# Dense experts: low parts between the PSUM sums, copies on single GpSimd sums, a split cast

**Trace summary.** The page is one execution under the profiler, slowest core; times in us unless marked ns, Lnnn a source line. Parts: engine busy times, 40 slices in busy tenths (PEclk is TensorE's granted clock), DMA queues, the critical chain, the costliest instruction groups (busy, mean ns, idle before and its releaser), DMA issues.

```text
span 1333.3 us, 31280 instructions
## 1 busy us (share of the span) xinstructions
PE 1288.8 (97%) x12075; PEld 1010.0 (76%) x12075; DVE 951.2 (71%) x1540; ACT 762.4 (57%) x1429; POOL 710.2 (53%) x859
## 2 busy tenths in 40 slices
PE   7999999999999999999999999999999999998997
PEld 3766767785478888888888888888888886556675
DVE  6999999666666777676677676767655654568984
ACT  6999999763255554555455455555534474226672
POOL 4666687633546767767675776777544500121211
PEclk9999999999999999999999999999999999999999
DMA  7454541012444341433434233323400122467940
GB/s 180 123 134 104 129 111 48 1 49 71 123 171 143 104 147 57 145 99 119 144 103 159 74 113 111 99 82 88 159 1 17 59 101 80 178 207 268 348 177 21
DMA packets 128740, 154.83 MB, mean 116 GB/s; under 512 B 9296, under 2 KB 88696, under 8 KB 128608
## 3 DMA queue, kind: packets, MB, share of 16 engines
q1 hardware_dynamic: 126144, 149.63, 36.5%
q0 software_dynamic: 2240, 3.35, 0.7%
q10 hardware_dynamic: 224, 0.02, 0.0%
HBM read 115.59 MB, written 39.36 MB: 116 GB/s over the span
## 4 chain that ended last, share of the span: by engine, by line
PE 70%; DVE 10%; ACT 9%; POOL 6%; issue 3%; DMA 1%; ACTq 0%; SPq 0%; POOLq 0%; DVEq 0%
PE ps L2130 8%; PE ps L2131 7%; PE ps L2132 7%; PE ps L2071 6%; PE ps L2073 6%; PE ps L2072 6%; PE ps L1972 5%; PE ps L2047 5%; PE ps L2050 5%; PE ps L2051 5%; DVE h_ring L1556 3%; PE ps L1960 2%; POOL parts L868 2%; PE ps L1962 2%; ACT parts L1107 2%
## 5 line engine op out<-in xcount | busy, mean ns | idle before, releaser
L2071 PE MATMUL ps<-x,w 128*128 128x256 f16 x1344 | 366.5, 273 | 8.0 <-ACT parts L1137 4.3
L2073 PE MATMUL ps<-x,w 128*128 128x256 f16 x1344 | 366.3, 273 | 0.0
L2072 PE MATMUL ps<-x,w 128*128 128x256 f16 x1344 | 366.3, 273 | 0.0
L2130 PE MATMUL ps<-w_seven,h_ring 128*128 128x256 f16 x1008 | 275.1, 273 | 7.4 <-DVE h_ring L1556 6.8
L2132 PE MATMUL ps<-w_seven,h_ring 128*128 128x256 f16 x1008 | 274.8, 273 | 0.0
L2131 PE MATMUL ps<-w_seven,h_ring 128*128 128x256 f16 x1008 | 274.8, 273 | 0.0
L2071 PEld LDWEIGHTS ps<-x,w 128*128 128x128 f16 x1344 | 131.2, 98 | 40.9 <-issue 12.0
L2073 PEld LDWEIGHTS ps<-x,w 128*128 128x128 f16 x1344 | 131.4, 98 | 15.3
L2072 PEld LDWEIGHTS ps<-x,w 128*128 128x128 f16 x1344 | 131.4, 98 | 14.3
L863 POOL TENSOR_TENSOR parts<-parts 128x256 f32<-128x256 f32 x72 | 62.6, 870 | 137.7 <-ACT parts L1116 137.7
L2130 PEld LDWEIGHTS ps<-w_seven,h_ring 128*128 128x128 f16 x1008 | 98.5, 98 | 27.3 <-DVE h_ring L1556 12.0
(11 more groups left out here) (265 smaller groups left out, 3182.1 us busy)
## 6 DMA issues: line engine op xcount, KB each, us to landing
w_ready<-w_out SPq DMA_DIRECT2D x48, 448.0 KB, 4.5
w_seven<-w_ready SPq DMA_DIRECT2D x42, 512.0 KB, 5.1
w_parts<-w1a SPq DMA_DIRECT2D x128, 128.0 KB, 2.7
w_parts<-w2a SPq DMA_DIRECT2D x48, 256.0 KB, 2.9
w_in<-w1b SPq DMA_DIRECT2D x4, 2048.0 KB, 9.8
w_in<-w2b SPq DMA_DIRECT2D x4, 2048.0 KB, 9.7
w_in_b<-w1b SPq DMA_DIRECT2D x4, 2048.0 KB, 10.6
w_in_b<-w2b SPq DMA_DIRECT2D x4, 2048.0 KB, 10.3
```

The costliest lines, as they stand in the source:

```text
L2071: pe.matmul(acc, w_hi, x_hi, start=(opens and kt == 0), stop=False, skip_group_check=not opens)
L2072: pe.matmul(acc, w_hi, x_lo, start=False, stop=False, skip_group_check=not opens)
L2073: last = pe.matmul(acc, w_lo, x_hi, start=False, stop=(kt == 1), skip_group_check=not opens)
L2130: pe.matmul(acc[:, p, :], a_hi, b_hi, start=begins, stop=False, skip_group_check=True)
```

**Old kernel.**

- median of 3 runs: 1336.66 us (1336.52 to 1339.96)
- the profiled execution: span from its first to its last instruction: 1333.3 us
- the profiled execution: its own time: not recorded beside its span; the span is 3.4 us below the median
- TensorE matmul busy: 1288.8 us, 97%
- VectorE, ScalarE, GpSimd busy: 951.2, 762.4, 710.2 us (71, 57, 53%)
- mean granted TensorE clock: 0.995
- chain that ended last: PE 70%, DVE 10%, ACT 9%, POOL 6%, issue 3%

**Task.**

```python
def _moe_ref(x, w_gate, w1, w2):
    N, D = x.shape                 # 1536, 512
    ...                            # P: gates from x @ w_gate, 8 rounds of normalising
    out = np.zeros((N, D), dtype=np.float32)
    for e in range(E):             # 8 experts, F = 1024
        h = np.maximum(x @ w1[e], 0.0)
        ye = h @ w2[e]
        out += P[:, e:e + 1] * ye
    return out.astype(np.float32)
```

**Change tried.** In the group ahead of a batch's second products (`before_seven`), VectorE makes the own low parts (slots 0 to 2) of the group before it between its two sums out of PSUM, and the low parts of the sums later. ScalarE's copy of product 7 waits for the first GpSimd sum of two groups earlier and its copy into slot 1 for all four, where the former waited for all four before. ScalarE reads the first bank before the high cast of the group before, but for `before_seven`. The cast of a second-weight block is split into slots 0 to 3 and 4 to 6; in the group after a batch, the second part comes after the read of the first bank, and VectorE's subtraction waits for both.

```diff
                 yield "group", g
             yield "plain", E - 1
+        def before_seven(g):
+
+            return g % FQ == 0 and FIRST_SEVEN + FQ <= g <= LAST_SEVEN
+
         def group_tiles(group):
             return range(GROUP_END[group - 1] if group else 0, GROUP_END[group])
...
                 act.activation(w7[:, i, 0, :, kt, :], w1_parts[kt][:, :, :], ACT.Copy, scale=W_SCALE
                                ).then_inc(w1_hi_ready, 1)
-            def w2_part(e, u):
+            def w2_part(e, u, slots=(slice(0, 4), slice(4, NP))):
                 unit = w2_unit(e, u)
                 act.wait_ge(w2_summed, 4 * unit + 4)
                 reached(act, w2_stored, 32 * unit)
-                act.activation(w2_out[:, 0, :, :], w2_parts[:, :, :], ACT.Copy, scale=W_SCALE).then_inc(w2_hi_ready, 1)
+                for some in slots:
+                    act.activation(w2_out[:, 0, some, :], w2_parts[:, some, :], ACT.Copy, scale=W_SCALE
+                                   ).then_inc(w2_hi_ready, 1)
             def take_later_x(t):
                 if t == QT:
...
                 act.wait_ge(products_done, product_count(g, 7))
                 reached(act, h_lo, g - 1)
                 if is_seven(g - 2):
-                    act.wait_ge(h_summed, 4 * seven_index(g - 2) + 4)
+                    act.wait_ge(h_summed, 4 * seven_index(g - 2) + 1)
                 act.activation(parts[g % 2][:, 2, :], f_bank[1], ACT.Copy).then_inc(p7_kept, 1)
             def rectify_both(g):
...
             def keep_u2(g):
                 act.wait_ge(products_done, product_count(g, 6))
+                if is_seven(g - 2):
+                    act.wait_ge(h_summed, 4 * seven_index(g - 2) + 4)
                 act.activation(parts[g % 2][:, 1, :], f_bank[2], ACT.Copy).then_inc(u2_kept, 1)
             def h_high(g):
...
                 act.wait_ge(products_done, product_count(g, 5))
                 act.activation(f_bank[3], f_bank[2], ACT.Copy).then_inc(c_seeded, 1)
-            def group(g, left, kept=lambda: None, before_third=lambda: None):
+            def group(g, left, kept=lambda: None, before_third=lambda: None, left_first=False):
                 seed_second(g)
                 keep_p7(g)
...
                     rectify_both(left)
                     take_c12(left)
                 keep_u2(g)
-                if left is not None:
+                if left is not None and left_first:
                     h_high(left)
                 take_c11(g)
+                if left is not None and not left_first:
+                    h_high(left)
                 if g < GE:
                     for t in TURNED_LATER.get(g, ()):
                         take_later_x(t)
...
                 reached(act, s12_added, 2 * m)
                 act.activation(s_bank[3], s_bank[2], ACT.Copy).then_inc(sc_seeded, 1)
-            def prepare_second(n):
+            def prepare_second(n, some):
                 ahead, batch = n // NB + 1, n % NB
                 if batch < 2 and ahead < E - 1:
-                    w2_part(ahead, 2 * batch + 1)
+                    w2_part(ahead, 2 * batch + 1, (some,))
             def first_preparations():
...
                     in_seven = NB <= n < NB * (E - 1)
                     last_w1 = in_seven and n % NB == 2
                     if in_seven and place == 0:
-                        group(k, left, lambda: prepare_second(n),
-                              (lambda: w1_part(n // NB + 1, 3, 0)) if last_w1 else lambda: None)
+                        group(k, left, lambda: prepare_second(n, slice(0, 4)),
+                              (lambda: w1_part(n // NB + 1, 3, 0)) if last_w1 else
+                              lambda: prepare_second(n, slice(4, NP)))
                     elif last_w1 and place == 1:
                         group(k, left, lambda: w1_part(n // NB + 1, 3, 1))
                     else:
-                        group(k, left)
+                        group(k, left, left_first=before_seven(k))
                     left = k
                 elif kind == "seven":
                     seven(k, left)
...
                                          ).then_inc(w1_lo_ready, 1)
             def w2_part(e, u):
-                dve.wait_ge(w2_hi_ready, w2_unit(e, u) + 1)
+                dve.wait_ge(w2_hi_ready, 2 * w2_unit(e, u) + 2)
                 dve.scalar_tensor_tensor(out=w2_out[:, 1, :, :], in0=w2_parts[:, :, :], scalar=W_SCALE,
                                          in1=w2_out[:, 0, :, :], op0=ALU.mult, op1=ALU.subtract
                                          ).then_inc(w2_lo_ready, 1)
...
                 dve.tensor_reduce(column_sum[:, :], Pm[:, :, :].rearrange("p t e -> p e t"),
                                   AX.X, ALU.add).then_inc(columns_in, 1)
-            def h_low(g):
+            def h_low_own(g):
                 part = parts[g % 2]
                 dve.wait_ge(h_hi, g + 1)
...
                     dve.scalar_tensor_tensor(out=low[:, 1, :, :], in0=part[:, 0:4, :], scalar=0.0,
                                              in1=low[:, 0, :, :], op0=ALU.max, op1=ALU.subtract).then_inc(h_lo, 1)
                     return
-                n, ring = seven_index(g), g % RING_H
+                ring = g % RING_H
                 dve.tensor_tensor(h_ring[:, ring, 1, 0:3, :], part[:, 0:3, :], h_ring[:, ring, 0, 0:3, :], ALU.subtract
                                   ).then_inc(h_lo, 1)
+
+            def h_low_sums(g):
+
+                if not is_seven(g):
+                    return
+                n, ring, part = seven_index(g), g % RING_H, parts[g % 2]
                 dve.wait_ge(h_summed, 4 * n + 4)
                 dve.tensor_copy(h_ring[:, ring, 0, 3:NP, :], part[:, 3:NP, :]).then_inc(sums_hi, 1)
                 dve.wait_ge(sums_hi, n + 1)
                 dve.tensor_tensor(h_ring[:, ring, 1, 3:NP, :], part[:, 3:NP, :], h_ring[:, ring, 0, 3:NP, :],
                                   ALU.subtract).then_inc(sums_lo, 1)
-            def group(g, todo, extra=lambda: None):
+            def h_low(g):
+
+                h_low_own(g)
+                h_low_sums(g)
+
+            def group(g, todo, extra=lambda: None, own_now=None):
                 for earlier in todo:
                     h_low(earlier)
...
                 dve.wait_ge(u2_kept, g + 1)
                 dve.tensor_tensor(parts[g % 2][:, 1, :], f_bank[1], parts[g % 2][:, 1, :], ALU.add
                                   ).then_inc(c21_ready, 1)
+                if own_now is not None:
+                    h_low_own(own_now)
                 dve.wait_ge(p7_kept, g + 1)
                 dve.wait_ge(c_seeded, g + 1)
                 dve.tensor_tensor(parts[g % 2][:, 2, :], f_bank[2], parts[g % 2][:, 2, :], ALU.add
...
                 m, e, tiles = n - NB, n // NB, FQ * (n % NB)
                 ahead, batch = e + 1, n % NB
-                for g in todo[:-1]:
-                    h_low(g)
+                h_low_sums(todo[0])
                 if batch == 2:
                     quarter(ahead, 1)
                 elif ahead < E - 1:
                     w2_part(ahead, 2 * batch)
-                h_low(todo[-1])
+                h_low(todo[1])
                 dve.wait_ge(seven_done, seven_count(n, 2))
                 for p in range(2):
                     add_gated(e, tiles + 2 * p, slice(0, XH), s_pairs[0][:, p, :], s11_added)
...
                     if last_w1 and place == 1:
                         w1_part(n // NB + 1, 3, 1)
                     ready = [g for g in todo if g < k - 1]
-                    group(k, ready, lambda: expert_step(k))
+                    group(k, ready, lambda: expert_step(k), k - 1 if before_seven(k) else None)
                     todo = [g for g in todo if g >= k - 1] + [k]
                     if last_w1 and place == 0:
                         w1_part(n // NB + 1, 3, 0)
```

**Effect.** Change in run time: +1.7%.

The changed kernel takes 1359.9 us (median of 4 runs, 1357.98 to 1364.43) against 1336.64 us (median of 4 runs, one more than above): a ratio of 1.0172, 95% interval 1.0149 to 1.0195, so it is slower by 23.3 us. The profiled execution spans 1356.2 us where the one of before spans 1333.3 us, at nearly the same mean granted clock (0.996 and 0.995).

What follows compares the result with a forecast made beforehand. TensorE was taken to set the time through the dense experts, streaming almost without a gap. 1336.7 + 29 us lost - 18 us won gave about 1347 us, range 1337 to 1354 us.

Steps and rivals of the forecast that it cites:

- 29 us lost to the split cast: Group after a batch: the sum that frees bank 1 comes late, so TensorE stands 2.9 us, ten times.
- I expect 18 us back: Dense experts: of about 20 us of TensorE waits to be had, the change wins back 18 us.
- The waits that the forecast counted: TensorE's waits: own low parts 6.8 us, first bank read 4.3 us, 5.6 us added, a little for third bank's copy.

**Why the prediction was half right.**

It forecast 1347 us, slower, from 29 us lost to the split cast and 18 us won by the rest. The side was right, the time was 13 us too low, and 1359.9 us lies above its range of 1337 to 1354 us.

**The main cause is the split of the second-weight cast, and it was foreseen.** The second half of the cast waits in ScalarE's list behind the read of a bank that TensorE fills only in that group; VectorE's subtraction needs both halves and stands in its list ahead of the sum that frees bank 1. The forecast was ten stalls of 2.9 us, 29 us; the trace of the changed kernel has ten, 26.4 us together. With the cast whole again and all else as changed the kernel took 1334.46 us, and with the split alone 1367.6 us. With the split kept and only VectorE's subtraction moved behind the bank sum it took 1332.55 us, so it is the order of VectorE's list that turns a late half into a stall. The forecast was a little high; the subtraction took 2.03 us where the row of before had 2.32 us, which is about the difference. What it left out is the clock: behind one of the ten waits TensorE ran for 13 matmuls at half its clock, 1.4 us more.

**The step that failed is "I expect 18 us back"**, the gain from low parts between the PSUM sums, copies on single GpSimd sums and the bank read ahead of the cast. These parts of the change gave back 3.5 us by TensorE's waits in the trace, and 2.3 permille of the time (interval 1.1 to 3.5), about 3 us, when timed with the cast whole. The waits that the forecast counted did go, from the group products above all. The waits were not over-counted, since TensorE lost 26.9 us to waits of its group and batch products before the change; the mistake was to take each of them for time won. But the waits stood in a row in front of one chain: GpSimd's sums, VectorE's cast and its subtraction, whose end TensorE needs 48 matmuls (5.2 us) after it begins a batch. Before the change that chain ended 5.0 to 6.0 us after the begin, and TensorE, held for some 0.55 us in the first product, reached the same point after about 5.8 us: the wait was there already, hidden behind the earlier one. After the change TensorE came earlier and the chain ended 5.5 to 6.9 us after the begin; 14.1 us of waits for it are new. This is the wait and the end of the chain in one batch before (it begins at 739.24 us; the chain ends at 745.20 us):

```profile
741.77 0.28 PE L2130 MATMUL ps<-w_seven,h_ring 128*128 128x256 f16 x1 [0.40 <-DVE h_ring L1556]
...
743.56 1.64 DVE L1561 TENSOR_TENSOR h_ring<-parts,h_ring 128x1024 f16<-128x1024 f32 x1
```

and in one after (it begins at 795.84 us; the chain ends at 802.29 us):

```profile
800.66 1.63 DVE L1578 TENSOR_TENSOR h_ring<-parts,h_ring 128x1024 f16<-128x1024 f32 x1
...
802.35 0.28 PE L2153 MATMUL ps<-w_seven,h_ring 128*128 128x256 f16 x1 [1.11 <-DVE h_ring L1578]
```

**Moving the own low parts is worth nothing by itself.** With them put back behind both sums (and the cast whole) the kernel took 1334.86 us against 1334.46 us. TensorE's waits in a batch's products are 18.7 and 18.6 us; the move only chooses in which product they are paid.

**That this chain holds the missing gain is shown in part.** With the cast whole and the one sum that the second product reads made first, the kernel took 1327.32 us against 1334.46 us: the 14.2 us of waits for the chain went and 7.1 us were won; the rest came back at VectorE's bank sum and at a ScalarE seed.

**Why the chain ends later** is read from overlaps and not isolated. GpSimd's four sums took a median of 3.82 us before and 4.56 us after, and 4.56 us as well with the own low parts in their old place, so that place is not the reason. In each trace the long sums are, but for a few that start beside VectorE's cast, those that start while VectorE runs a subtraction with both inputs in SBUF. After the change the first sum starts a median of 1.0 us instead of 0.8 us ahead of the batch, while VectorE's subtraction of the group before ends, in the batch that was read, 0.1 us after its begin instead of 0.3 us ahead of it, so they overlap for 1.1 us instead of 0.5 us, and this first sum takes 1.67 us instead of 1.06 us. That is nearly all of the growth of the four. A run in which the two never overlap was not tried.

**What to carry to other kernels.**

When an operation is split and one part is moved later, look in the list of every engine that waits for the whole: what stands behind that wait is delayed too, and 0.83 us of casting can so cost 2.6 us of matmuls. A row of waits on an engine near 97% busy is a bound on the gain and not a sum of gains: before each is counted, ask when the next input on the same chain would be ready if the wait were gone. And where a wait only changes its place between two runs of equal time, shorten the chain behind it, for instance by making first the one part that is read first.

**What the runs showed of the hardware.**

**GpSimd's sums beside VectorE.** A GpSimd sum of 128x256 fp32 takes 0.71 to 0.73 us alone, and 0.87 to 2.39 us when it starts during a VectorE subtraction with both inputs in SBUF (110 sums of the changed kernel between 380 and 1100 us; the longest meet the 128x1792 weights). Beside VectorE's sum out of PSUM it takes 0.72 to 0.73 us; five that start during VectorE's cast from SBUF take 1.21 to 1.22 us. This is GpSimd's timeline in the changed kernel:

```profile
716.30 1.67 POOL L867 TENSOR_TENSOR parts<-parts 128x256 f32<-128x256 f32 x1 [0.90 <-ACT parts L1122]
717.93 1.44 POOL L868 TENSOR_TENSOR parts<-parts 128x256 f32<-128x256 f32 x1
719.33 0.72 POOL L870 TENSOR_TENSOR parts<-parts 128x256 f32<-128x256 f32 x1
720.13 0.73 POOL L872 TENSOR_TENSOR parts<-parts 128x256 f32<-128x256 f32 x1
```

and VectorE's beside it:

```profile
716.16 1.23 DVE L1578 TENSOR_TENSOR h_ring<-parts,h_ring 128x1024 f16<-128x1024 f32 x1
717.30 0.42 DVE L1593 TENSOR_TENSOR parts<-ps,parts 128x256 f32<-128x256 f32 x1
717.63 1.15 DVE L1567 TENSOR_TENSOR h_ring<-parts,h_ring 128x768 f16<-128x768 f32 x1
```

The first sum ends at 717.97 us, 0.58 us after the subtraction that ran when it started (to 717.39 us), and the second at 719.37 us, 0.59 us after the own low parts (to 718.78 us): nearly as if each had begun when VectorE's operation ended. Of the 110 sums, 105 end 0.57 to 0.60 us after it, however long they took; the other five run beside two VectorE operations that share one row. The Trainium skill says in "SBUF — State Buffer", section "Who interferes with whom", that a VectorE instruction with two SBUF inputs contends with a GpSimd instruction that reads SBUF, and that the one that loses stands still rather than sharing; these rows agree with it. It goes the other way too: VectorE's 128x1024 subtraction takes 1.22 to 1.23 us alone, and up to 1.64 us when it starts during a GpSimd sum. No run here takes the overlap away, so its price in the kernel's time is not measured.

**A split cast.** The 128x1792 cast took ScalarE 1.70 us in one piece, and 1.06 and 0.83 us in two. Where the two pieces follow each other they take 1.79 us together, so the split itself costs about 0.09 us. This cost the kernel nothing that can be seen: with the split kept and VectorE's subtraction moved it took 1332.55 us, no longer than with the cast whole (1334.46 us).

**TensorE's clock behind a wait.** In the changed kernel, behind one wait of 2.51 us, the granted clock fell to 0.50, the lower of its two levels (1.2 GHz), for about 2.6 us:

```profile
583.84 0.40 PE L2094 MATMUL ps<-x,w 128*128 128x256 f16 x1 [2.51 <-DVE parts L1593]
...
584.24 0.42 PE L2096 MATMUL ps<-x,w 128*128 128x256 f16 x1
```

With the split alone it fell behind three of the ten waits. The others, of 2.42 to 2.66 us, were followed by matmuls 0.109 us apart, and why some waits are followed by the lower clock and others not is not shown.
